# Two fixed first slots of expert 0, taken from the first two batches and routed inside attention's last round

### What is the reference?

```python
attn_out = _attn_ref(**attn_kwargs)                      # (4, 8, 32 + 512, 64)
x = attn_out.transpose(0, 2, 1, 3).reshape(2176, 512)    # heads side by side
# mixture of experts
logits = x @ w_gate                                      # 512 x 8
e_idx = np.argmax(logits, axis=1)
logits_s = logits - logits.max(-1, keepdims=True)
probs = np.exp(logits_s); probs /= probs.sum(-1, keepdims=True) + 1e-09
gate_w = probs[np.arange(N), e_idx]
eom = 1.0 / (1.0 + np.exp(-(x @ w_output_gate)))
for e in range(E):
    mask = e_idx == e
    ye = np.maximum(x[mask] @ w1[e], 0.0) @ w2[e]
    out[mask] = gate_w[mask, None] * eom[mask, e, None] * ye
# last layer: elu(out @ w_in) @ w_out
```

### What was edited?

The router of the first two batches (eight blocks, 1024 local tokens) is moved into the last duo of attention. Of these tokens, those whose best expert is 0 are numbered, the first 256 of them give the row numbers of slots 0 and 1 by a small one-hot matmul, and these two slots are gathered and computed while the routing of all tokens goes on. All other tokens of expert 0 start at slot 2; a term `gap` stands for a count under 256 among the early tokens. The stores of the first two batches have a semaphore of their own, the load of expert 1's weights now follows the stores of the last batch and the first gather, and the splitting of these weights is moved between the first slots on ScalarE and VectorE. The diff, cut to its core:

```diff
-    SLOTS = (N + E * (P - 1)) // P
+    EARLY = 2
+    ET = 2 * QT
+    SLOTS = (N + E * (P - 1)) // P + EARLY
...
-        RT_B, RL_B, RB_B, RC_B, SR_B, SG_B, OR_B = [5, 6], [7, 0], 1, 4, 6, 7, 7
+        RT_B, RL_B, RB_B, RC_B, SR_B, SG_B, OR_B = [5, 6], [7, 7, 0, 7, 0], [7, 3], 6, 7, 7, 7
+        EP_B, EP_AT, EI_AT = 7, ET * 2 * E, ET * 2 * E + ET
...
                 if isinstance(job, int) and job == 2 and n < NST:
                     if n == 4:
-                        sp.wait_ge(s_xst, 16 * (B + 1))
+                        sp.wait_ge(s_xe, 16 * (EARLY + 1))
+                        sp.wait_ge(s_xst, 16 * (B + 1 - EARLY))
...
+            def store_globals(b0, b1, stored):
+                sp.wait_ge(s_xg, 16 * 4 * b1)
+                sp.dma_start(x_rows.rearrange("(b r) c -> b r c", b=B)[b0:b1, 0:SG, :],
+                             X[SG * b0:SG * b1, TT - 1, :]).then_inc(stored, 16)
+
             for b in range(B - 1):
                 store_x(b)
                 place_global(b)
+                if b == EARLY - 1:
+                    store_globals(0, EARLY, s_xe)
 
             sp.wait_ge(s_yst, 16 * YPAD)
             place_global(B - 1)
             sp.wait_ge(s_O, LAST)
             sp.wait_ge(s_X, LAST)
+            store_x(B - 1)
+            store_globals(EARLY, B, s_xst)
+            sp.wait_ge(s_xrow, 16)
...
-            pool.wait_ge(s_xst, 16 * (B + 1))
-            for n in range(3):
-                load_x(n)
+            pool.wait_ge(s_xe, 16 * (EARLY + 1))
+            for n in range(EARLY):
+                pool.wait_ge(s_row, n + 1)
+                if n > 0:
+                    pool.wait_ge(s_Tx, n)
+                pool.indirect_dma_start(xrow[:, :], None, x_rows[0:EARLY * (SG + SL), :],
+                                        bass.IndirectOffsetOnAxis(ap=erow[:, n:n + 1], axis=0)).then_inc(s_xrow, 16)
+            pool.wait_ge(s_xst, 16 * (B + 1 - EARLY))
+            load_x(EARLY)
...
+                    if last and 2 * r < ET:
+                        route_xT(2 * r)
...
             attn_P1(DUOS - 1, 3)
-            unit(0)
+            route_xT(8)
+            route_xT(9)
             attn_P1(DUOS - 1, 4)
-            for u in range(1, len(UNITS)):
-                unit(u)
-            for n in range(PIECES):
-                expert1_hi(n)
+            route_xT(10)
+            route_xT(11)
+            for u in range(12, len(UNITS), 2):
+                route_xT(u)
...
+            slot_xth(0)
             act.wait_ge(s_dl, 1)
             act.activation(el[:, :, :], dl[:, :, :], ACT.Exp).then_inc(s_exps, 1)
             act.wait_ge(s_zl, 1)
             act.activation(ze[:, :], zsum[:, :], ACT.Exp, scale=-1.0).then_inc(s_exps, 1)
...
+            slot_relu(0)
+            slot_xth(1)
+            slot_hth(0)
+            slot_relu(1)
+            for n in range(HALF):
+                expert1_hi(n)
+            slot_hth(1)
+            slot_xth(2)
+            for n in range(HALF, PIECES):
+                expert1_hi(n)
+            slot_relu(2)
+            slot_xth(3)
+            slot_hth(2)
...
+            def early_counts():
+
+                dve.wait_ge(s_rB, EARLY)
+                link(dve.tensor_copy(L[:, 0:ET, :], bank(RB_B[0], ET * 2 * E).rearrange("p (t e) -> p t e", t=ET)))
+                link(dve.tensor_reduce(m17[:, 0:ET], L[:, 0:ET, 0:E], AX.X, ALU.max))
+                link(dve.tensor_tensor(eis[:, :], L[:, 0:ET, 0], m17[:, 0:ET], ALU.is_equal))
+                dve.tensor_tensor_scan(ecx[:, 1:ET + 1], ones_s[:, 0:ET], eis[:, :], 0.0,
+                                       ALU.mult, ALU.add).then_inc(s_eis, 1)
+
+            def early_position():
+                dve.wait_ge(s_epos, 1)
+                link(dve.scalar_tensor_tensor(epos[:, :], eis[:, :], -float(P * ET), bank(EP_B)[:, EP_AT:EP_AT + ET],
+                                              ALU.mult, ALU.add))
+
+            def early_onehot(n):
+                rows = slice(n * P, (n + 1) * P)
+                dve.tensor_tensor(ohe[:, :, rows], iota_e[:, rows].unsqueeze(1).to_broadcast([P, ET, P]),
+                                  epos[:, :].unsqueeze(2).to_broadcast([P, ET, P]), ALU.is_equal).then_inc(s_eoh, 1)
+
+            def early_rows(n):
+                dve.wait_ge(s_eid, n + 1)
+                at = EI_AT + 2 * n
+                link(dve.tensor_copy(esum[:, n:n + 1], bank(EP_B)[:, at:at + 1]))
+                dve.scalar_tensor_tensor(erow[:, n:n + 1], esum[:, n:n + 1], float(SG), bank(EP_B)[:, at + 1:at + 2],
+                                         ALU.add, ALU.add).then_inc(s_row, 1)
...
+            route_LT(1)
             attn_P2(DUOS - 1, 3)
             attn_out(DUOS - 1, 2)
-            unit(1)
+            early_counts()
             attn_P2(DUOS - 1, 4)
+            early_position()
+            early_onehot(0)
             attn_out(DUOS - 1, 3)
+            early_onehot(1)
+            early_rows(0)
             attn_out(DUOS - 1, 4)
-            for u in range(2, len(UNITS)):
-                unit(u)
-            dve.wait_ge(s_rc, 10 + B)
-            link(dve.tensor_copy(idh[:, :], idf[:, :]))
-            link(dve.tensor_tensor(idl[:, :], idf[:, :], idh[:, :], ALU.subtract))
+            early_rows(1)
+            for u in range(13, len(UNITS), 2):
+                if UNITS[u][1] == KD - 1:
+                    route_LT(UNITS[u][0] - 1)
+                route_xT(u)
             route_LT(GROUPS - 1)
+            slot_xtl(0)
             dve.wait_ge(s_rB, GROUPS)
...
+            link(dve.tensor_scalar(gap[:, :], inc[:, 0, ET - 1:ET], -float(EARLY * P), 0.0, ALU.add, ALU.min))
+            link(dve.scalar_tensor_tensor(nE[:, 0:1], nE[:, 0:1], -float(EARLY * P), gap[:, :], ALU.add, ALU.subtract))
...
-            link(dve.tensor_tensor_scan(cs[:, :], ones_s[:, 0:E], cE[:, :], 0.0, ALU.mult, ALU.add))
+            link(dve.tensor_tensor_scan(cs[:, :], ones_s[:, 0:E], cE[:, :], float(EARLY), ALU.mult, ALU.add))
...
+            slot_xtl(1)
             position(sposf[:, :], exs[:, :, :])
+            link(dve.scalar_tensor_tensor(near[:, :], sposf[:, :], float(EARLY * P), gap[:, :].to_broadcast([P, TT]),
+                                          ALU.is_lt, ALU.mult))
+            link(dve.tensor_tensor(sposf[:, :], sposf[:, :], near[:, :], ALU.add))
...
+            slot_htl(0)
...
-            slot_xtl(0)
+            slot_xtl(EARLY)
...
+            slot_y(0)
+            slot_htl(1)
             for n in range(HALF):
                 expert1_lo(n)
-            slot(0, first=True)
-
-            position(posf[:, :], exc[:, :, :])
-            slot_htl(0)
+            slot_xtl(3)
+            slot_y(1)
+            slot_htl(2)
             for n in range(HALF, PIECES):
                 expert1_lo(n)
+            position(posf[:, :], exc[:, :, :])
...
+                    if last:
+                        if r == 0:
+                            pe.wait_ge(s_wg, 32)
+                            pe.wait_ge(s_wgz, 1)
+                            pe.wait_ge(s_stack, KD)
+                            pe.wait_ge(s_Tc, 6 * DUOS)
+                        if 2 * r < ET:
+                            route_T(2 * r)
+                            route_T(2 * r + 1)
+                        if r == 2 or r == 4:
+                            route_L(r // 2 - 1)
...
+            def early_position():
+                pe.wait_ge(s_eis, 1)
+                at = slice(EP_AT, EP_AT + ET)
+                pe.matmul(bank(EP_B)[:, at], tri[:, :], eis[:, :], start=True, stop=False)
+                pe.matmul(bank(EP_B)[:, at], onesb[:, :], ecx[:, 0:ET], start=False, stop=True).then_inc(s_epos, 1)
+
+            def early_rows(n):
+                pe.wait_ge(s_eoh, n + 1)
+                if n > 0:
+                    pe.wait_ge(s_row, n)
+                at = EI_AT + 2 * n
+                for t in range(ET):
+                    m = pe.matmul(bank(EP_B)[:, at:at + 2], ohe[:, t, n * P:(n + 1) * P], ide[:, t, :],
+                                  start=(t == 0), stop=(t == ET - 1))
+                m.then_inc(s_eid, 1)
+
+            def counts():
+                pe.wait_ge(s_oh, 1)
+                flat = ohb[:, :, :].rearrange("p t e -> p (t e)")
+                pe.matmul(bank(RC_B)[:, 0:TE], tri[:, :], flat, start=True, stop=True)
+                pe.matmul(bank(RC_B)[:, 256:256 + TE], onesb[:, :], flat, start=True, stop=True).then_inc(s_cnt, 1)
...
+            attn_P(DUOS - 1, 3)
+            attn_O(DUOS - 1, 2)
+            route_back(0)
+            route_back(1)
+            route_T(8)
+            route_T(9)
+            attn_P(DUOS - 1, 4)
+            early_position()
+            attn_O(DUOS - 1, 3)
+            unit(8)
+            early_rows(0)
+            attn_O(DUOS - 1, 4)
+            unit(9)
+            early_rows(1)
+            for u in range(10, len(UNITS) - 1):
+                unit(u)
+            pe.wait_ge(s_rTc[0], len(UNITS) // 2)
             slot_T(0)
```

(194 more changed lines are left out.)

88 lines of the change are left out of this document (20 added, 68 removed).

### What did one profiled run look like?

The page is one execution under the profiler, slowest core; times in us unless marked ns, Lnnn a source line. Parts: engine busy times, 40 slices in busy tenths (PEclk is TensorE's granted clock), DMA queues, the critical chain, the costliest instruction groups (busy, mean ns, idle before and its releaser), DMA issues.

```text
span 846.0 us, 17493 instructions
## 1 busy us (share of the span) xinstructions
PE 789.8 (93%) x5099; PEld 651.0 (77%) x5100; DVE 428.5 (51%) x1120; ACT 405.6 (48%) x940; POOL 115.2 (14%) x231
## 2 busy tenths in 40 slices
PE   4999998919999999999999999999999999999994
PEld 3676776617888888878878888888899888889994
DVE  2667676587246654657257653434344443443441
ACT  5879997321143653656245543333343342334332
POOL 7233443000111111111110001000100010001001
PEclk9999999958999999999999999999999999999998
DMA  9667775741125455579236211001100000001001
GB/s 194 165 153 175 175 170 171 261 171 38 38 90 196 161 189 170 177 246 300 76 111 196 73 51 38 1 0 51 41 11 25 26 37 0 25 25 50 0 25 38
DMA packets 106965, 87.51 MB, mean 103 GB/s; under 512 B 76532, under 2 KB 77812, under 8 KB 106932
## 3 DMA queue, kind: packets, MB, share of 16 engines
q1 hardware_dynamic: 95492, 68.15, 27.9%
q0 software_dynamic: 7600, 17.31, 6.0%
q10 hardware_dynamic: 3840, 1.62, 0.8%
HBM read 71.59 MB, written 15.20 MB: 103 GB/s over the span
## 4 chain that ended last, share of the span: by engine, by line
PE 83%; ACT 4%; DVE 3%; issue 3%; POOL 3%; DMA 2%; SPq 1%; ACTq 0%; DVEq 0%; POOLq 0%
PE ps L1479 22%; PE ps L1469 22%; PE ps L1405 13%; PE ps L1426 11%; PE ps L1415 2%; PE ps L1188 2%; PE ps L1265 2%; PE ps L1231 1%; PE ps L1260 1%; PE ps L1211 1%; ACT scores L663 1%; PE ps L1313 1%; PE ps L1448 1%; PE ps L1387 1%; ACT weights_hi L673 1%
## 5 line engine op out<-in xcount | busy, mean ns | idle before, releaser
L808 ACT ACTIVATE h_relu<-ps 128x384 f32<-128x384 f32 (+1 forms) x80 | 42.7, 534 | 165.0 <-DVE h_min L1160 165.0
L1469 PE MATMUL ps<-x2T_hi,weights_hi 128*128 128x384 f32 (+1 forms) x320 | 114.8, 359 | 0.0
L1469 PE MATMUL ps<-x2T_lo,weights_hi 128*128 128x384 f32 (+1 forms) x320 | 114.4, 357 | 0.0
L1469 PE MATMUL ps<-x2T_hi,weights_lo 128*128 128x384 f32 (+1 forms) x320 | 114.3, 357 | 0.0
L1479 PE MATMUL ps<-weights_hi,elu_hi 128*128 128x512 f32 x272 | 108.5, 399 | 0.6 <-DVE weights_lo L897 0.6
L1479 PE MATMUL ps<-weights_hi,elu_lo 128*128 128x512 f32 x272 | 107.3, 394 | 0.0
L1479 PE MATMUL ps<-weights_lo,elu_hi 128*128 128x512 f32 x272 | 107.0, 393 | 0.0
L1164 DVE SCALAR_TENSOR_TENSOR h_relu<-h_min,h_relu 128x384 f32<-128x384 f32 (+1 forms) x80 | 49.0, 612 | 90.7 <-ACT h_min L809 90.7
L1160 DVE TENSOR_SCALAR h_min<-ps 128x384 f32<-128x384 f32 (+1 forms) x80 | 48.7, 609 | 73.5 <-PE ps L1469 73.5
L1167 DVE TENSOR_TENSOR elu_lo<-h_relu,elu_hi 128x384 fp32r<-128x384 f32 (+1 forms) x80 | 49.0, 612 | 50.7 <-ACT elu_hi L811 50.7
L811 ACT ACTIVATE elu_hi<-h_relu 128x384 fp32r<-128x384 f32 (+1 forms) x80 | 45.4, 568 | 54.3 <-DVE h_relu L1164 54.3
(11 more groups left out here) (233 smaller groups left out, 1449.2 us busy)
## 6 DMA issues: line engine op xcount, KB each, us to landing
stage_a<-in_moe_w SPq DMA_DIRECT2D x64, 256.0 KB, 3.8
stage_b<-in_moe_w SPq DMA_DIRECT2D x48, 256.0 KB, 4.9
y_sorted<-y_row POOLq DMA_DIRECT2D x20, 256.0 KB, 2.4
x_rows<-x_tiles SPq DMA_DIRECT2D x4, 1024.0 KB
expert_raw<-in_moe_w SPq DMA_DIRECT2D x4, 1024.0 KB, 8.2
q_rows<-in_q_l SPq DMA_DIRECT2D x30, 128.0 KB, 3.0
v_windows<-in_v_l SPq DMA_DIRECT2D x15, 256.0 KB, 3.2
k_rows<-in_k_l SPq DMA_DIRECT2D x28, 128.0 KB, 3.0
```

The source lines that it names most:

```text
L808: act.activation(rl[:, f % 2, 0:w], bank(U_B[f % 2], w), ACT.Relu).then_inc(s_rl, 1)
L1469: a = pe.matmul(bank(U_B[f % 2], w), wt[:, k * F2 + f * P:k * F2 + (f + 1) * P], x[:, k, 0:w], start=(k == 0 and x is x2h[z] and wt is wh) ...
```

### What were the times without the change?

| | before |
|---|---|
| median of 3 runs | 844.91 us (843.34 to 847.86) |
| time of the profiled execution | 847.44 us |
| span of its profile | 846.0 us |
| mean granted TensorE clock | 0.973 |
| TensorE busy (PE) | 789.8 us, 93% |
| VectorE busy (DVE) | 428.5 us, 51% |
| ScalarE busy (ACT) | 405.6 us, 48% |
| GpSimd busy (POOL) | 115.2 us, 14% |

### What was predicted before the run?

TensorE was taken to bound the kernel except where routing of all tokens stands alone, with VectorE's chain there. Of at most about 23 us, 16 were kept after VectorE, sort-wait and small-matmul costs: 844.9 - 16 = 829 us, range 821 to 843.

### What happened to the run time?

Change in run time: -0.4%.

| | before | after |
|---|---|---|
| median | 846.15 us (843.34 to 852.58, 20 runs) | 842.16 us (839.56 to 847.10, 20 runs) |
| time of the profiled execution | 847.44 us | 840.24 us |
| its span | 846.0 us | 838.5 us |
| mean granted TensorE clock | 0.973 | 0.988 |
| TensorE busy | 789.8 us | 792.7 us |

The ratio after to before is 0.996, with a 95% interval of 0.9945 to 0.9974: faster by 4.0 us in the medians.

The account below looks back on a forecast made before the run.

Parts of the forecast that it names:

- the hole: Routing of all tokens, 165 to 195 us: TensorE idle some 18 us, clock 0.50; filling it gives at most about 23 us.
- Longer work on VectorE and the wait for the sort: VectorE's routing chain grows perhaps 5 us, TensorE still waits for sort operands after the early work; tiny matmuls cost 1 us.
- Expert 0 stays at four slots: Two fixed early slots add none if early batches give 256 of its tokens, or all but at most 256; six in ten.
- The routing of two batches only moves: Routing of two batches goes from behind attention into its last round, where TensorE is nearly full; no separate size given.
- What was won at the slots stays won to the end: Not written out in the prediction; its sum carries the kept 16 us to the end, with no term for later losses.
- I keep 16 us: 844.9 - 16: Whole kernel: of at most about 23 us, 16 us kept after the costs, giving 829 us without an extra slot.
- an extra slot of 12.34 us: Expert 0 needs one more slot; with a poor filling (8 us won) 849 us, alone about 841 us; slower by over 0.5%: 0.10.

### Why the gain was real in the hole and small at the end

The forecast was 829 us, 16 us less than before; measured were 4.0 us less (842.2 us for 846.2 us). A slot is 128 rows of one expert, and H is its first stage, x times w1.

- *The hole is TensorE idle for 18 us, with a halved clock, and the early slots fill it: at most 23 us.* Right, but for the clock at its start. H of slot 1 ended 23.1 us earlier in the profile, and the granted clock from 175 to 195 us was 1.00 for 0.50. From 165 to 175 us it was 0.80, and 0.50 to 0.65 in the profiles of the four other kernels that hold the change, so that the first early matmuls still ran slowly (1.10 us a pair for 0.63).
- *Longer work on VectorE and the wait for the sort take back about 7 us, 16 us stay.* Right in size for what lies behind the routing: from VectorE's last copy of the logits to the end of H of slot 3 it took 63.8 us before and 47.3 us after, and 62.8 to 63.0 us and 46.3 to 47.2 us in the profiles of the other kernels without and with the change. That H of slot 3 as a whole ended 16.6 us earlier (232.6 to 215.9 us) is in part the luck of these two profiles: the kernel before with nothing but untaken code added had it at 230.1 us, and the three other kernels with the change that leave its routing as it is had it at 218.5 to 218.8 us. By the medians about 13 us were kept at slot 3 (an estimate: the 4.0 us measured and the 9.2 us lost behind it, below).
- *Expert 0 stays at four slots, six chances in ten.* It stayed so: 20 slots, and the split of expert 2's weights, made at expert 1's first slot, comes behind slot 4 in both profiles.
- *The routing of two batches only moves.* Short by 1 to 3 us: from the global rows of the seventh of attention's eight duos to the last copy of the logits it took 37.8 us before and 38.7 us after, and 39.4 to 40.9 us in three other kernels with the same routing. SyncE's queue waits 3 us in it for global rows to land before it may go on, and TensorE then idles 3.2 to 3.9 us for the last batch's global rows. With that store moved to a later place the idle was 1.1 us and the median 2.7 us lower; how much of this is the store's is not settled.
- *What was won at the slots stays won to the end.* This step failed, in the sum "I keep 16 us: 844.9 - 16": it took the other slots at 12.34 us and the last layer as it was, and put nothing for them. The spans close so: 16.6 us ahead at slot 3; 16 slots of 12.52 for 12.34 us take 2.9; a slot of 16.17 for 14.50 us, slot 15, takes most of another 1.5, as the granted clock dropped behind a wait that is itself no longer than before (1.84 for 1.90 us); then the last layer takes 3.0 for loading its code a second time, 1.0 ahead of its first store (two more empty turns of the slot loop, which has its number of turns from the planned slots), 0.8 in the two of its chunks that have three blocks. 16.6 - 9.2 = 7.4 us, against spans 7.5 us apart. The drop of the clock at slot 15 comes in all five kernels with the change and in none of the three without; why is open.

The main cause of the small outcome is therefore not in the filling of the hole. It is that the constant EARLY in the number of planned slots widened two tables, which moved the operand tiles behind them by 32 bytes, and that the longer program put the last layer's loop where its code has to be loaded again. With two more empty turns of the slot loop, which come from the same constant, these are 7.7 of the 9.2 us. The first two were tried each by itself. With 32 bytes of room more and nothing else, which puts the tiles at a better place than before, the changed kernel took 837.6 us (ratio to before 0.992, where the change has 0.996). With 122 untaken instructions and nothing else it took 837.5 us (0.992). With the planned slots, and so the tables, the tiles and the empty turns of the slot loop, as before, and the code moved by these untaken instructions, it took 834.1 us (0.988), with the rest of the change in full. The first cause was also put alone into the kernel before: 32 bytes of room made it slower, 848.0 for 845.0 us, the slot 12.52 for 12.34 us. With the store of the global rows moved as well the changed kernel took 831.4 us (0.982), 14.7 us less than before and near the 16 us that the forecast had kept.

The other side that the forecast named, an extra slot of 12.34 us, did not come up.

### What carries over to other kernels?

After any edit, compare the pitch of loops that the edit does not touch, first: if a run of equal matmuls takes another time than before at the same granted clock, look at the start addresses of their operands and not at the algorithm. Keep the tiles that TensorE reads in a hot loop behind a fixed address, so that no small table ahead of them can move them, and try one spacer. Then look at the instruction queue's packets in the profile: more of them in a loop that ran already means that its code is loaded again, and untaken instructions ahead of it can take that away. And take more than one profile before an early part is called won: the same early code put the end of slot 3's H 2.9 us apart in four profiles here.

### What did the runs show of the hardware that was not expected?

The median distance from one matmul to the next was about 234, 229 and 227 ns. The rows of x and h that other engines write moved along with these tiles, so that it is TensorE's own reading that costs is argued and not shown. The Trainium skill, "SBUF — State Buffer", section "Operand start alignment", asks for a multiple of the element size and says that this is about legality and not speed; all these addresses are legal, and the difference in speed is what the runs show.
- A loop of 1618 instructions on TensorE (each matmul counted as a load and a multiply) ran its second turn with no second load of its code in six of eight kernels, and with nine packets of 16 KB and some 3 us more in two, the change and the change with the spacer, whose code is the same. The Trainium skill, "Runtime: NRT & Kernel Launch", section "Instruction fetch mechanics", gives TensorE 128 KiB, 2048 instructions, refilled first in, first out, in blocks of 16 KiB: by that such a loop can fit. The packets of 16 KB agree; that it fits or not by its place alone is what these runs show, and the rule for it stays open.
- Two more empty turns of a loop on every engine took 0.8 to 1.0 us where its end met a tight start, although TensorE's own arrival there did not change: ScalarE goes through them at 0.57 us each and comes later to its work for the last layer.
- The same wait of 1.8 to 1.9 us of TensorE at slot 15 was followed by a drop of the granted clock from 1.00 to 0.50 in five kernels, with pairs of matmuls at 1.06 us for 0.63, and by none in three. It cost 1.5 to 1.7 us each time.
